# Masked score corners written by VectorE instead of added by mask products, and the first score group in two halves

### Which function is being tuned?

```python
scores = scale * np.matmul(q, k.transpose(0, 1, 3, 2))
block_i = pos[:, None] // 64
block_j = pos[None, :] // 64
scores = np.where(block_i >= block_j, scores, -1e9)
scores = scores - np.max(scores, axis=-1, keepdims=True)
attn = np.exp(scores)
attn = attn / (np.sum(attn, axis=-1, keepdims=True) + 1e-09)
return np.matmul(attn, v)
```

### Which lines change?

In groups 1 to 3 the six mask products of a pair go. VectorE instead waits until both heads' scores of a group stand in PSUM, writes -8e9 into the corner of both with one memset over two banks (64 partitions, 2 x 64 elements), waits for that, and takes the maxima. The two operands of the mask products and their six memsets at the start go too. In group 0 the 576 keys are computed as two halves of 288 in two banks, where they were 512 and 64, and the maximum and the exponential read both halves as one two-dimensional tile.

```diff
@@ -50,7 +50,9 @@
 GROUP_END = [3, 5, 7, 9]
 NG = len(GROUPS)
 
-S_COL = [0, 576, 704, 0, 512, 0, 512, 0, 512]
+S_BANK = 512
+S_HALF = SEQ // 2
+S_COL = [0, S_HALF, S_BANK + S_HALF, 0, S_BANK, 0, S_BANK, 0, S_BANK]
 
 S_READY = [1, 1, 1, 2, 3, 4, 5, 6, 7]
 BANK_END = [3, 3, 3, 4, 5, 6, 7, 8, 9]
@@ -160,8 +162,6 @@
         kd = [sb(f"kd{t}", [P, SEQ], F32, a) for t in range(2)]
         qbd = [sb(f"qbd{t}", [P, NBOTH, P], F32, a) for t in range(2)]
         qd = [sb(f"qd{t}", [P, SEQ - NBOTH * BLOCK], F32, a) for t in range(2)]
-        mask_rows = sb("mask_rows", [P, P], BF16, a)
-        mask_vals = sb("mask_vals", [P, BLOCK], BF16, a)
         wst = sb("wst", [P, WCOLS], F32, a)
         still = sb("still", [P, P], BF16, a)
         vd = [sb(f"vd{t}", [P, 2, KC, HD], F32, a) for t in range(2)]
@@ -262,7 +262,7 @@
         w_hi = sem("w_hi")
         w_split = sem("w_split")
         bd_zero = sem("bd_zero")
-        mask_set = sem("mask_set")
+        corner_set = sem("corner_set")
         k_scaled = sem("k_scaled")
         s_done = sem("s_done")
         max_done = sem("max_done")
@@ -374,9 +374,15 @@
         def p_tile(k):
             return prob[:, POFF[k]:POFF[k] + KEYS[k]]
 
+        def p_like_s(k):
+
+            return p_tile(k).rearrange("p (b n) -> p b n", b=2) if KEYS[k] == SEQ else p_tile(k)
+
         def s_tile(g, k):
 
-            return psS[:, 2 * (g % 2):2 * (g % 2) + 2, :].rearrange("p b n -> p (b n)")[:, S_COL[k]:S_COL[k] + KEYS[k]]
+            if KEYS[k] == SEQ:
+                return psS[:, 0:2, 0:S_HALF]
+            return psS[:, 2 * (g % 2) + S_COL[k] // S_BANK, S_COL[k] % S_BANK:S_COL[k] % S_BANK + KEYS[k]]
 
         def unit_parts(t, u):
 
@@ -740,7 +746,7 @@
             def exps(n, t, g):
                 for k in GROUPS[g]:
                     act.wait_ge(max_done, NBLK * n + BANK_END[k])
-                    act.activation(p_tile(k), s_tile(g, k), ACT.Exp, bias=nmax[t][:, k:k + 1], scale=1.0,
+                    act.activation(p_like_s(k), s_tile(g, k), ACT.Exp, bias=nmax[t][:, k:k + 1], scale=1.0,
                                    accum_out=sums[t][:, k:k + 1]).then_inc(exp_done, 1)
 
             def evacuate_x(n):
@@ -958,9 +964,16 @@
                 dve.reciprocal(rinv[t][:, cols], sums_eps[t][:, cols]).then_inc(rinv_done, 1)
 
             def maxima(n, t, g):
+                if g > 0:
+
+                    h0, h1 = GROUPS[g]
+                    dve.wait_ge(s_done, NS * n + S_READY[h1])
+                    banks = psS[0:BLOCK, 2 * (g % 2):2 * (g % 2) + 2, KEYS[h0] - BLOCK:KEYS[h0]]
+                    dve.memset(banks, MASKED).then_inc(corner_set, 1)
+                    dve.wait_ge(corner_set, (NG - 1) * n + g)
                 for k in GROUPS[g]:
                     dve.wait_ge(s_done, NS * n + S_READY[k])
-                    dve.tensor_reduce(nmax[t][:, k:k + 1], s_tile(g, k), AX.X, ALU.max, negate=True).then_inc(max_done, 1)
+                    dve.tensor_reduce(nmax[t][:, k:k + 1], s_tile(g, k), AX.XY if KEYS[k] == SEQ else AX.X, ALU.max, negate=True).then_inc(max_done, 1)
 
             def probs_even(n, t, u):
 
@@ -1001,14 +1014,8 @@
             for t in range(2):
                 dve.memset(qbd[t][0:HD, :, HD:P], 0.0).then_inc(bd_zero, 1)
                 dve.memset(qbd[t][HD:P, :, 0:HD], 0.0).then_inc(bd_zero, 1)
-            dve.memset(mask_rows[:], 0.0).then_inc(bd_zero, 1)
-            dve.memset(mask_vals[:], 0.0).then_inc(bd_zero, 1)
             for t in range(2):
                 dve.memset(vd[t][HD:P, :, 4, :], 0.0).then_inc(zeroed, 1)
-            dve.wait_ge(bd_zero, 6)
-            for h in range(2):
-                dve.memset(mask_rows[HD * h:HD * h + 1, 0:BLOCK], 1.0).then_inc(mask_set, 1)
-                dve.memset(mask_vals[HD * h:HD * h + 1, :], MASKED).then_inc(mask_set, 1)
             for g in range(2):
                 maxima(0, 0, g)
             split_weights(0)
@@ -1293,24 +1300,20 @@
             def scores_both(t):
 
                 for k in GROUPS[0]:
-                    for k0 in range(0, KEYS[k], 512):
-                        k1 = min(k0 + 512, KEYS[k])
-                        col = S_COL[k] + k0
-                        last = pe.matmul(psS[:, col // 512, col % 512:col % 512 + k1 - k0], qbd[t][:, QSLOT[k], :], kd[t][:, k0:k1],
-                                         start=True, stop=True)
+                    if KEYS[k] == SEQ:
+                        for half in range(2):
+                            last = pe.matmul(psS[:, half, 0:S_HALF], qbd[t][:, QSLOT[k], :], kd[t][:, half * S_HALF:(half + 1) * S_HALF],
+                                             start=True, stop=True)
+                    else:
+                        last = pe.matmul(s_tile(0, k), qbd[t][:, QSLOT[k], :], kd[t][:, 0:KEYS[k]], start=True, stop=True)
                 last.then_inc(s_done, 1)
 
             def scores_heads(t, g):
 
-                places = []
                 for k in GROUPS[g]:
                     h, i = TILES[k]
                     half = slice(HD * h, HD * h + HD)
-                    dst = psS[:, 2 * (g % 2) + h, S_COL[k] % 512:S_COL[k] % 512 + KEYS[k]]
-                    pe.matmul(dst, qd[t][half, P * (i - 1):P * i], kd[t][half, 0:KEYS[k]], start=True, stop=False)
-                    places.append((half, dst[:, KEYS[k] - BLOCK:KEYS[k]]))
-                for half, dst in places:
-                    pe.matmul(dst, mask_rows[half, :], mask_vals[half, :], start=False, stop=True).then_inc(s_done, 1)
+                    pe.matmul(s_tile(g, k), qd[t][half, P * (i - 1):P * i], kd[t][half, 0:KEYS[k]], start=True, stop=True).then_inc(s_done, 1)
 
             def scores(n, t, g):
 
@@ -1388,8 +1391,7 @@
             pe.wait_ge(warm_zero, 1)
             for _ in range(WARM):
                 pe.matmul(psO[:, 1, 0:P], still[:], still[:], start=True, stop=True)
-            pe.wait_ge(bd_zero, 6)
-            pe.wait_ge(mask_set, 4)
+            pe.wait_ge(bd_zero, 4)
             scores_ready(0, 0)
             for g in range(2):
                 scores(0, 0, g)
```

### What did one profiled run look like?

The page is one execution under the profiler, slowest core; times in us unless marked ns, Lnnn a source line. Parts: engine busy times, 40 slices in busy tenths (PEclk is TensorE's granted clock), DMA queues, the critical chain, the costliest instruction groups (busy, mean ns, idle before and its releaser), DMA issues.

```text
span 591.2 us, 11960 instructions
## 1 busy us (share of the span) xinstructions
PE 567.0 (96%) x3505; PEld 476.6 (81%) x3505; DVE 395.9 (67%) x1105; ACT 247.0 (42%) x631; POOL 247.8 (42%) x278
## 2 busy tenths in 40 slices
PE   7999999999999999999999999999999997999993
PEld 5666666666678999998998999899899975777772
DVE  4787877878762131874687387388559887488881
ACT  4675766667562121113112122121211452587771
POOL 4768677776851110221222023023113322276774
PEclk9999999999999999999999999999999999999997
DMA  5344535344304002002001100200101630799910
GB/s 170 91 129 112 149 87 148 111 130 129 106 28 169 5 10 98 2 1 102 7 0 37 71 0 0 106 0 0 71 37 45 249 117 5 309 417 412 372 36 19
DMA packets 32620, 60.39 MB, mean 102 GB/s; under 512 B 13821, under 2 KB 20093, under 8 KB 29392
## 3 DMA queue, kind: packets, MB, share of 16 engines
q1 hardware_dynamic: 30736, 57.61, 28.4%
q0 software_dynamic: 1856, 2.44, 1.3%
HBM read 50.36 MB, written 11.45 MB: 105 GB/s over the span
## 4 chain that ended last, share of the span: by engine, by line
PE 74%; ACT 5%; DMA 5%; issue 5%; POOL 3%; DVE 2%; SPq 2%; POOLq 1%; DVEq 1%; ACTq 0%
PE psS L1463 38%; PE psO L1343 8%; PE psT L1508 8%; PE psT L1364 7%; PE psS L1508 4%; ACT prob L743 4%; PE psS L1310 4%; PE psS L1299 4%; POOL wL L651 3%; DMA rows<-token_list 2%; DMA raw<-wexp 2%; PE psT L1534 1%; DMA token_list<-meta,row_idx 1%; DVE wL L1155 1%; DVE yo L1240 1%
## 5 line engine op out<-in xcount | busy, mean ns | idle before, releaser
L1463 PE MATMUL psS<-xsH,WH 128*128 128x384 f32 x432 | 145.8, 337 | 1.2 <-ACT m L809 1.2
L1463 PE MATMUL psS<-xsH,WL 128*128 128x384 f32 x432 | 144.5, 335 | 0.0
L1463 PE MATMUL psS<-xsL,WH 128*128 128x384 f32 x432 | 144.5, 334 | 0.0
L643 POOL TENSOR_TENSOR hL<-hmax,hH 128x384 fp32r<-128x384 f32 x36 | 43.2, 1201 | 210.0 <-ACT hH L813 200.2
L1034 DVE SCALAR_TENSOR_TENSOR dot_junk<-xo,w9b 128x512 bf16<-128x512 f32 x135 | 104.5, 829 | 0.1
L576 POOL TENSOR_SCALAR prob<-prob,rinv 128x576 f32<-128x576 f32 (+2 forms) x144 | 81.3, 582 | 33.8 <-DVE rinv L958 33.8
L963 DVE TENSOR_REDUCE nmax<-psS 128x1 f32<-128x576 f32 (+2 forms) x144 | 66.2, 505 | 25.0 <-PE psS L1299 20.0
L1463 PEld LDWEIGHTS psS<-xsH,WH 128*128 128x128 f32 x432 | 81.1, 188 | 1.6 <-ACT m L809 1.4
L1463 PEld LDWEIGHTS psS<-xsL,WH 128*128 128x128 f32 x432 | 81.1, 188 | 0.2
L1463 PEld LDWEIGHTS psS<-xsH,WL 128*128 128x128 f32 x432 | 81.1, 188 | 0.0
L743 ACT ACTIVATE prob<-psS,nmax 128x576 f32<-128x576 f32 (+2 forms) x144 | 76.6, 547 | 9.0 <-DVE nmax L963 9.0
(11 more groups left out here) (191 smaller groups left out, 885.5 us busy)
## 6 DMA issues: line engine op xcount, KB each, us to landing
raw<-wexp SPq DMA_DIRECT2D x24, 1024.0 KB, 9.9
wst<-wpack SPq DMA_DIRECT2D x16, 384.0 KB, 3.2
kraw<-kT SPq DMA_DIRECT2D x16, 288.0 KB, 3.2
out<-xo SPq DMA_DIRECT2D x18, 256.0 KB, 2.1
x_rows<-xo SPq DMA_DIRECT2D x18, 256.0 KB, 2.3
vd<-v_main SPq DMA_DIRECT2D x16, 256.0 KB, 3.1
qd<-qT SPq DMA_DIRECT2D x16, 192.0 KB, 2.6
w9b<-w SPq DMA_DIRECT2D x1, 2304.0 KB, 8.8
```

Source lines behind the costliest of these rows:

```text
L643: pool.tensor_tensor(hL[:, j, :], hmax[j % 2][:], f32(hH[:, j, :]), ALU.subtract).then_inc(h_lo, 1)
L1463: last = pe.matmul(psS[:, m, 0:TB], w_up(wb, m, kc, j), xb[:, kc, :], start=(kc == 0 and r == 0), stop=(kc == DC - 1 and r == 2))
```

### How long did it take before?

| | |
|---|---|
| median of three runs | 594.64 us |
| time of the profiled execution | 593.02 us |
| its span in the profile | 591.2 us |
| TensorE matmuls busy | 567.0 us (96%) |
| VectorE busy | 395.9 us (67%) |
| ScalarE busy | 247.0 us (42%) |
| GpSimd busy | 247.8 us (42%) |
| mean granted TensorE clock | 0.992 |

### What was expected?

TensorE hardly rests, but its fixed order also waits on other engines. A pair grows by 0.30 less 0.08 less 0.13, or 0.09 us; over 15 pairs and the start some 1.5 us, giving 596.0 us, range 590 to 601.

### Faster or slower?

New time over old: 1.0076, so slower.

The kernel became slower: a median of 598.81 us (596.9 to 600.93, seven runs) beside 594.34 us for the kernel before in the same comparison, a ratio of 1.0076 with a 95% interval of 1.0054 to 1.0098, some 4.5 us. The profiled execution took 600.93 us with a span of 599.0 us; it was the longest of the seven.

A forecast was written before the change was run, and what follows sets the result against it.

The forecast's parts named there:

- +0.30 us for the memset: Group 1: memset, 0.27 us plus 0.03 us wait, delays maxima, the copy releasing transposes, and exponentials releasing group 3's scores.
- -0.08 us for the halves: Group 0's scores: small passes' weight loads follow every 0.13 us, so two 64-column passes cost extra; halves save 0.08 us a pair.
- -0.13 us for the mask products of group 3: Behind group 3, values simply follow TensorE's queue; removing its mask products gains 104.67 less 104.54, 0.13 us a pair.
- There the copy has the last word: Transposes behind groups 1 and 2 start 0.12 us after mask products, but VectorE's PSUM copy releases them; removal alone gains nothing.
- The way to the other side: Memset under 0.1 us hides entirely: up to 0.13 + 0.08 us a pair off, some of 0.12 us twice, near 590.5 us.
- 15 pairs and the start some 1.5 us: Whole attention: growth of 0.09 us a pair, over 15 pairs and the start, adds some 1.5 us.

### Why was the prediction right on the direction of the pair and short on its size?

The main cause is the memset ahead of group 1's maxima, with the wait on it. Without these two alone a pair (from the start of its values to the next pair's) took 10.34 us instead of 10.60 us. From the first pair's values to the last pair's the kernel before took 158.35 us, the change without these two 158.49 us, and the change with them 162.43 us (with small products in TensorE's gaps), all three with the clock at 1.00. With group 1's mask products back, and the memsets of groups 2 and 3 kept, a pair took 10.24 us, and the kernel 592.86 us beside 593.89 us before, which is no difference beyond the noise. VectorE was busy for 33.45 of the 40 us from 60 to 100 us, and yet had no slack there: it waits for group 1's scores, takes the maxima, and then copies the transposes that hold up the next ones on TensorE.

The forecast was 596.0 us within 590 to 601 us; 598.81 us came. That it lies inside says little, for the range reached from faster to slower: 1.4 us more than before were forecast and 4.5 us measured, and the largest chance, 0.43, stood on a change within 0.5%; what came, slower by 0.76%, had 0.31. The sum was +0.30 us for the memset, -0.08 us for the halves and -0.13 us for the mask products of group 3, +0.09 us a pair; +0.22 us was measured. The runs, each one change apart, give the terms:

| step | pair, us | difference |
|---|---|---|
| before | 10.38 | |
| group 0 in halves | 10.27 | -0.11 |
| memsets for the products of groups 2 and 3 | 10.24 | -0.03 |
| products of group 1 out, wait for both heads | 10.34 | +0.10 |
| memset of group 1 and the wait on it | 10.60 | +0.26 |

- Behind groups 1 and 2, "There the copy has the last word, so taking the products away gains nothing by itself": right. With the change the transposes behind groups 1 and 2 were still released by VectorE's copies.
- The halves, estimated at 0.08 us from the pace of weight loads: right. Alone they took 0.11 us off a pair.
- The memset, estimated at 0.27 us and 0.03 us for the wait, from the maxima of other lengths: the sum was right, 0.29 us from its start to the maximum's, and 0.26 us of it reached the pair. The split was not: the row is 0.165 us long and 0.12 us pass behind it, where the 0.03 us had come from no row. The way to the other side, a memset that hides entirely, did not come: this one stands between group 1's scores and the copy.
- "Only behind group 3 do the values simply follow TensorE's queue ... a gain of 0.13 us": this step failed. From group 3's scores to the values TensorE took 0.66 us with the products (104.01 to 104.67 us in the trace before) and 0.63 us without (109.06 to 109.69). The values' weight loads sat idle ahead of their start for 0.33 us without the products and 0.24 us with them, so most of the time that the products filled was spent waiting anyway; for what, the trace does not say (it shows no releaser). Reading the distance of two starts as the cost of the first was the mistake; the gain is 0.03 us. By 0.10 us the sum came out too small here.
- The wait for both heads was not priced, and this too made the sum too small by 0.10 us. Without group 1's products and memset, and with that wait, a pair was 0.10 us longer than with the products. The maxima then began 1.29 us after group 1's scores instead of 1.19 us. Whether the second head's wait makes that or the score products' own completion comes later than the first mask product's was not separated.
- "15 pairs and the start some 1.5 us": too little also at the ends. With small products in TensorE's gaps and the clock at 1.00, the last pair's values started 4.1 us later than before the change (184.06 against 179.94 us; before the change the attention ran to some 183 us, not 165 us): 0.04 us at the first pair's values, 0.49 us in the next, 12 times 0.22 us, or 2.6 us, in the middle, and 0.78 and 0.21 us in the last two. That is nearly the whole measured loss.

Of these 0.78 us only 0.30 us are group 1's memset again. Without it and its wait the last full pair took 11.80 us, where it took 11.33 us before and 12.10 us with them; the 0.21 us of the pair behind it stayed whole. In the last full pair VectorE subtracts two pieces of the next stage's input right ahead of group 1's maxima. Before the change the two took 1.03 us, and GpSimd's subtraction for WL had ended before them:

```profile
161.84 1.81 POOL L581 TENSOR_TENSOR WL<-wst,WH 128x768 f32 x1
...
163.84 1.03 DVE L981 TENSOR_TENSOR xsL<-xT,xsH 128x384 fp32r<-128x384 f32 x2 [0.23 <-ACT xsH L765]
```

With the change they took 1.63 us, beside GpSimd's, which started 6.1 us after the start of the values before it instead of 5.3 us. Then memset, maxima and copy come in line while TensorE waits:

```profile
168.78 1.82 POOL L587 TENSOR_TENSOR WL<-wst,WH 128x768 f32 x1
...
169.85 1.63 DVE L994 TENSOR_TENSOR xsL<-xT,xsH 128x384 fp32r<-128x384 f32 x2 [0.23 <-ACT xsH L771]
...
171.50 0.17 DVE L972 MEMSET psS<- 64x128 f32 x1
...
173.60 1.09 PE L1367 MATMUL psT<-ident,prob 128*128 128x128 f32 x4 [1.03 <-DVE PT L982]
```

The wait of 1.03 us is new. Without group 1's memset and its wait, 0.73 us of it remained:

```profile
166.34 0.63 PE L1368 MATMUL psT<-ident,prob 128*128 128x128 f32 x4 [0.73 <-DVE PT L983]
```

GpSimd was as late (6.1 us) with the memsets in groups 2 and 3 alone, and on time (5.3 us) with the halves alone, so it is the memsets of groups 2 and 3 that push it back. That the overlap with GpSimd is what made the subtractions longer is read from the traces; no run moved one of the two alone.

Open is how much of the median the clock adds. The run of the change with a mean clock of 0.992 took 596.9 us and the one with 0.984 took 600.93 us, but with small products in TensorE's gaps, where the runs stood between 0.989 and 0.993, the ratio was 1.0072 against 1.0076, inside both intervals.

### What carries over to other kernels?

Price moved work at the place where it stands in the other engine's order: of three equal memsets one cost 0.26 us a pair in the middle of the attention, and the other two, together with the products they replaced, came out 0.03 us ahead there. Look at the ends of a loop by themselves: in the last full pair the other two were not free, for they made GpSimd late. A short instruction's worth on a busy engine is not the distance to the next start: see first whether the next one would have waited there anyway. And where one engine's result now needs a write and a wait on that write before it can be read, count from start to start, not by the row.

### What did the runs show of the hardware?

The memset's row is 165 ns in all 22 of 60 to 140 us, while the next maximum starts 0.29 us after its start, and 0.41 us after it in some of group 3's. The Trainium skill, "PSUM — Partial Sum Buffer", section "Specifications (TRN2)", gives 1.04 ns an element for a VectorE memset of 2-byte elements into PSUM, timed from the rows around it and not from its own; by that rate 128 elements are an estimated 0.13 us. Here too the rows around it tell more than its own, but with one size of memset no run separates a rate from a fixed part. Whether the wait could go was not tried. The Trainium skill, "VectorE: DVE Perf Modes", section "The DRAIN you can't avoid", says that a VectorE instruction may read stale data of the one right before it when no semaphore stands between them. No run here shows that.

Two VectorE subtractions of 128x384 from SBUF took 1.03 us together after GpSimd's 1.8 us subtraction had ended (the kernel before). The first of them took 1.04 to 1.17 us instead of 0.56 us in the five runs in which GpSimd's was still running, and the second 0.55 us in all.

TensorE's clock fell to its lower level in the change's profiled execution at about 12.9 us (its mean was 0.73 from 12 to 14 us), during the third of three waits of 0.75, 0.42 and 1.18 us in the first pair, with only scores between them. The fall cost that execution some 2.95 us up to the first values. Before the change, waits of 0.72, 0.39 and 0.88 us with mask products between them had left it at 1.00, and with small products in the last two of these gaps it did not fall. But in the execution without group 1's memset the same waits of 0.75, 0.42 and 1.18 us left it at 1.00 as well. So such waits do not always bring a fall, and one execution of each kernel does not show that the small products held the clock up.
